# Late gates computed ahead of the placing and mapped together with the ids; idle rows scattered ahead of the zeros for dropped rows

## The edit

VectorE now computes the gates and splits them into three parts inside late_ranks, after the kept rows are known and ahead of late_place, and writes all five carried values in one product. TensorE maps ids and gates in one multiplication of 40 columns in place of 16 and 24, and late_gates is gone from it, with the small mapping of the idle rows that are kept. VectorE reads the gates right after the ids, and late_end is gone. The exponential for the late gates moves on ScalarE ahead of copy_x of job 9. The idle rows are scattered with the ids that they were gathered by, kept or not, and the twelve scatters of zeros wait until those have landed and come after. Not shown are the allocations of tiles and semaphores that are no longer used, the number of chained steps (89 to 87) and the removal of LAST_AT; carried2 now holds NV = 5 values.

```diff
@@ -92,11 +92,10 @@
 
 IDLE_AT = (G + 1) * E
 PASS_AT = IDLE_AT + (G + 1) * SPLIT
-LAST_AT = 64
 LATE_AT = 96
 NP = 3
 LATE = 2
-BODY_STEPS = 89
+BODY_STEPS = 87
 
 
 def program(nc, q_cols, k_cols, k_rows, v_rows, w_route, moe_w1, moe_w2, moe2_w1, moe2_w2, capacity, consts, out):
@@ -182,8 +178,7 @@
         leaves = sb("leaves", [P, G])
         kept8 = sb("kept8", [P, G, E], BF16)
         count8 = sb("count8", [P, E])
-        carried2 = sb("carried2", [P, G, NID, E], BF16)
-        carried2_g = sb("carried2_g", [P, G, NV - NID, E], BF16)
+        carried2 = sb("carried2", [P, G, NV, E], BF16)
         ps_g = ps("ps_g", [P, 512], ctx)
 
         def last_hot(i, g):
@@ -570,7 +563,7 @@
             def scatter_idle(e):
 
                 nc.gpsimd.indirect_dma_start(
-                    out=out, out_offset=bass.IndirectOffsetOnAxis(ap=idle_out_id[:, e:e + 1], axis=0),
+                    out=out, out_offset=bass.IndirectOffsetOnAxis(ap=idle_id[:, e:e + 1], axis=0),
                     in_=idle_yo[:, e], in_offset=None,
                     bounds_check=N - 1, oob_is_err=False).then_inc(idle_stored, 16)
 
@@ -615,14 +608,14 @@
                 hold(pool, ids_ready[1], r + 1)
                 for job in late[0:3]:
                     gather_late(job)
-                hold(pool, dropped_found, r + 1)
-                for g in range(G):
-                    scatter_dropped(g)
-                win.read(r)
-                hold(pool, idle_out_ready, r + 1)
                 hold(pool, y_taken, late[0].n + 1)
                 for e in range(SPLIT):
                     scatter_idle(e)
+                win.read(r)
+                hold(pool, dropped_found, r + 1)
+                hold(pool, idle_stored, r * 32 + 32)
+                for g in range(G):
+                    scatter_dropped(g)
                 for e, job in enumerate(late):
                     if 1 <= e < E - 2:
                         hold(pool, turned, job.n + 1)
@@ -636,7 +629,6 @@
                 nc.gpsimd.drain()
                 for a in range(2):
                     hold(pool, next_free[a], r * 64 + 64)
-                hold(pool, idle_stored, r * 32 + 32)
                 hold(pool, dropped_stored, r * 192 + 192)
                 hold(pool, yo_free[0], r * 176 + 176)
                 hold(pool, block_scaled, r + 1)
@@ -813,6 +805,8 @@
                 relu(jobs[0], 1)
                 for this, nxt in zip(jobs, jobs[1:]):
                     if nxt.kind == 0:
+                        if nxt.at == E + 1:
+                            exp_late()
                         if nxt.at != E:
                             copy_x(nxt)
                         split(nxt, 2)
@@ -822,8 +816,6 @@
                         split(nxt, 3)
                         if nxt.at == E:
                             copy_y()
-                        if nxt.at == E + 1:
-                            exp_late()
                         if nxt.at == ALONE - 1:
                             split(jobs[ALONE], 0)
                         relu(nxt, 0)
@@ -975,15 +967,15 @@
 
                 nc.vector.tensor_tensor(dst[:], repeat(vals[:, :, NID:], 3, E), repeat(expert_of, 2, NV - NID), ALU.mult).then_inc(done, 1)
 
-            def find_ids(tb, ids, done, chain):
-
-                found = ps_e[:, 0:tb * NID * E].rearrange("p (t v e) -> p t v e", t=tb, v=NID)
+            def find_ids(tb, ids, done, chain, nv=NID):
+
+                found = ps_e[:, 0:tb * nv * E].rearrange("p (t v e) -> p t v e", t=tb, v=nv)
                 chain.step(nc.vector.tensor_scalar(found_id[:, 0:tb], found[:, :, 0], float(N), None, ALU.add))
                 nc.vector.tensor_tensor(ids[:], found_id[:, 0:tb], found[:, :, 1], ALU.add).then_inc(done, 1)
 
-            def find_gates(tb, dst, done, chain):
-
-                part = ps_e[:, 0:tb * (NV - NID) * E].rearrange("p (t v e) -> p t v e", t=tb, v=NV - NID)
+            def find_gates(tb, dst, done, chain, nv=NV - NID):
+
+                part = ps_e[:, 0:tb * nv * E].rearrange("p (t v e) -> p t v e", t=tb, v=nv)[:, :, nv - (NV - NID):]
                 chain.step(nc.vector.tensor_copy(gate_sum[:, 0:tb], part[:, :, 0]))
                 chain.step(nc.vector.tensor_tensor(gate_sum[:, 0:tb], gate_sum[:, 0:tb], part[:, :, 1], ALU.add))
                 nc.vector.tensor_tensor(dst[:], gate_sum[:, 0:tb], part[:, :, 2], ALU.add).then_inc(done, 1)
@@ -1164,7 +1156,10 @@
                 chain.put(nc.vector.tensor_tensor(rank2[:], rank2[:], offset[:], ALU.add))
                 chain.step(nc.vector.tensor_scalar(keep[:], rank_all[:], cap_now[:, 0:1], None, ALU.is_lt))
                 chain.step(nc.vector.tensor_tensor(kept8[:], hot10[:, :, 0:E], over_e(keep[:]), ALU.mult))
-                carry(carried2, 0, G, kept8, E).then_inc(carried_ready[1], 1)
+                gates(gate2, ex, chain, exp_done[1], r + 1)
+                gate_parts(gate2, chain)
+                nc.vector.tensor_tensor(carried2[:], repeat(vals[:], 3, E), repeat(kept8[:], 2, NV), ALU.mult
+                                        ).then_inc(carried_ready[1], 1)
 
             def late_place():
 
@@ -1176,14 +1171,6 @@
                 chain.done()
                 nc.vector.scalar_tensor_tensor(out=dropped[:], in0=keep[:], scalar=float(N), in1=leaves[:],
                                                op0=ALU.mult, op1=ALU.add).then_inc(dropped_found, 1)
-
-            def late_gates(chain):
-
-                gates(gate2, ex, chain, exp_done[1], r + 1)
-                gate_parts(gate2, chain)
-                carry_gates(carried2_g, hot10[:, :, 0:E], gates_carried[1])
-                chain.step(nc.vector.tensor_tensor(idle_kept[:], idle_in[:], repeat(keep[:], 2, SPLIT), ALU.mult))
-                carry(idle_last, 0, G, idle_kept, SPLIT).then_inc(idle_last_ready, 1)
 
             def late_windows(chain):
 
@@ -1199,14 +1186,6 @@
                 chain.put(nc.vector.scalar_tensor_tensor(out=offset[:], in0=leaves[:], scalar=final[:, 0:1], in1=offset[:],
                                                          op0=ALU.mult, op1=ALU.add))
                 chain.step(nc.vector.tensor_scalar(passes[:], passes[:], 1.0, None, ALU.add))
-
-            def late_end(chain):
-
-                dve.wait_ge(gates_mapped[1], r + 1)
-                find_gates(2, slot_gate1, gates_placed[1], chain)
-                part = ps_e[:, LAST_AT:LAST_AT + NID * SPLIT].rearrange("p (v e) -> p v e", v=NID)
-                chain.step(nc.vector.tensor_scalar(idle_found[:], part[:, 0], float(N), None, ALU.add))
-                nc.vector.tensor_tensor(idle_out_id[:], idle_found[:], part[:, 1], ALU.add).then_inc(idle_out_ready, 1)
 
             win = Windows(dve)
             with dve.Fori(0, win.reg) as r:
@@ -1262,18 +1241,17 @@
                 late_place()
                 split(jobs[E + 1], 2)
                 dve.wait_ge(slots_mapped[1], r + 1)
-                find_ids(2, slot_id1, ids_ready[1], chain)
+                find_ids(2, slot_id1, ids_ready[1], chain, NV)
+                find_gates(2, slot_gate1, gates_placed[1], chain, NV)
                 relu(jobs[E + 1], 0)
                 split(jobs[E + 1], 3)
                 relu(jobs[E + 1], 1)
                 late_dropped(chain)
-                late_gates(chain)
                 late_windows(chain)
                 for job in jobs[E + SPLIT:]:
                     if job.at == E + SPLIT:
                         split(job, 2)
                         relu(job, 0)
-                        late_end(chain)
                         split(job, 3)
                         relu(job, 1)
                         continue
@@ -1594,17 +1572,7 @@
 
                 pe.wait_ge(slots_ready[1], r + 1)
                 pe.wait_ge(carried_ready[1], r + 1)
-                map_slots(slots1, 2, carried2, NID * E, 0, slots_mapped[1])
-
-            def late_gates():
-
-                pe.wait_ge(gates_carried[1], r + 1)
-                pe.wait_ge(ids_ready[1], r + 1)
-                pe.wait_ge(idle_last_ready, r + 1)
-                for g in range(G):
-                    pe.matmul(ps_e[:, LAST_AT:LAST_AT + NID * SPLIT], idle_slots[:, g, :],
-                              idle_last[:, g].rearrange("p v e -> p (v e)"), start=(g == 0), stop=(g == G - 1))
-                map_slots(slots1, 2, carried2_g, (NV - NID) * E, 0, gates_mapped[1])
+                map_slots(slots1, 2, carried2, NV * E, 0, slots_mapped[1])
 
             pe.wait_ge(carried_ready[0], 1)
             win = Windows(pe)
@@ -1627,8 +1595,6 @@
                     if this.at == E - 1:
                         add_last(0)
                         last_logits()
-                    elif this.at == E + 1:
-                        late_gates()
                     elif this.at == E + 2:
                         win.read(r)
                     hidden(nxt, 1, (lambda: add_last(1)) if this.at == E - 1 else None)
```

(5 more changed lines are left out.)

## The program it belongs to

```python
# attention
for t in range(S):
    state = gamma * state + einsum('bhd,bhe->bhde', k[:, :, t], v[:, :, t])
    y[:, :, t] = scale * einsum('bhd,bhde->bhe', q[:, :, t], state)
# layer 1, for the rows with x @ w_skip > 0; the others stay as they are
e_idx = argmax(xc @ w_gate)
y[mask] = gate_w[mask, None] * (relu(xc[mask] @ w1[e]) @ w2[e])
out[do_compute] = xc + y
# layer 2
expert_idx = argmax(x @ w_gate); gate_w = softmax(x @ w_gate)[expert_idx]
for i in range(N):
    if counts[e] < capacity: disp[e, counts[e]] = x[i]; counts[e] += 1; keep[i] = True
y = einsum('ecf,efd->ecd', relu(einsum('ecd,edf->ecf', disp, w1)), w2)
out[i] = gate_w[i] * y[expert_idx[i], pos[i]] if keep[i] else 0
```

## The kernel as it stood

| | us |
|---|---|
| median of 3 runs | 389.05 (388.94 to 390.07) |
| the profiled execution's own time | 389.41 |
| its span | 387.6 |
| TensorE busy in the span | 375.0 (97%) |
| TensorE busy from 190 to 230 us | 40.00 |
| VectorE busy from 190 to 230 us | 25.76 |
| ScalarE busy from 190 to 230 us | 15.90 |
| GpSimd busy from 190 to 230 us | 21.95 |
| median from issue to landing, gathers issued from 200 to 262 us | 5.2 (3.6 to 8.6) |

### Profiler output for the unedited kernel

The page is one execution under the profiler, slowest core; times in us unless marked ns, Lnnn a source line. Parts: engine busy times, 40 slices in busy tenths (PEclk is TensorE's granted clock), DMA queues, the critical chain, the costliest instruction groups (busy, mean ns, idle before and its releaser), DMA issues.

```text
span 387.6 us, 7552 instructions
## 1 busy us (share of the span) xinstructions
PE 375.0 (97%) x2864; PEld 340.0 (88%) x2864; DVE 267.3 (69%) x518; ACT 171.2 (44%) x218; POOL 99.6 (26%) x82
## 2 busy tenths in 40 slices
PE   4999999999999999999999999999999999999994
PEld 3888888788899899989989989989989899898983
DVE  2877778574999899999786748564484636647350
ACT  2344543515335424543442556545444655446410
POOL 1020000230432234142606888603022130020202
PEclk9999999999999999999999999999999999999999
DMA  7999999289999999999802289977566466330100
GB/s 272 355 378 381 340 340 324 60 279 413 390 387 390 391 372 381 340 335 340 326 1 88 82 293 306 346 276 272 179 241 248 155 261 207 141 137 0 54 0 36
DMA packets 56675, 98.04 MB, mean 253 GB/s; under 512 B 8628, under 2 KB 20788, under 8 KB 56512
## 3 DMA queue, kind: packets, MB, share of 16 engines
q1 hardware_dynamic: 46480, 82.90, 60.2%
q0 software_dynamic: 5088, 11.05, 8.5%
q10 hardware_dynamic: 5072, 3.61, 3.1%
HBM read 89.58 MB, written 12.68 MB: 264 GB/s over the span
## 4 chain that ended last, share of the span: by engine, by line
PE 94%; ACT 1%; DMA 1%; issue 1%; DVE 1%; POOL 0%; SPq 0%; ACTq 0%; DVEq 0%; POOLq 0%
PE ps_h L1487 40%; PE ps_y L1522 31%; PE ps_s L1323 4%; PE ps_u L1335 3%; PE ps_o L1378 3%; PE ps_r L1391 3%; PE ps_y L1534 3%; PE ps_t L1456 3%; PE ps_o L1370 2%; DMA table<-in_consts 1%; PE ps_h L1311 1%; PE ps_e L1447 1%; ACT w_hi L752 0%; POOL out L586 0%; PE ps_t L1574 0%
## 5 line engine op out<-in xcount | busy, mean ns | idle before, releaser
L1023 DVE TENSOR_TENSOR w_lo<-raw,w_hi 128x2048 fp32r<-128x2048 f32 x48 | 109.4, 2289 | 22.1 <-ACT w_hi L752 21.6
L752 ACT CAST w_hi<-raw 128x2048 fp32r<-128x2048 f32 x48 | 90.6, 1902 | 7.6 <-PE ps_y L1522 6.0
L1487 PE MATMUL ps_h<-x_f,raw 128*128 128x128 f32 x768 | 88.9, 276 | 0.8 <-ACT x_f L757 0.8
L1487 PEld LDWEIGHTS ps_h<-x_f,raw 128*128 128x128 f32 x768 | 87.9, 192 | 1.9 <-issue 1.0
L1522 PE MATMUL ps_y<-w_hi,h_hi 128*128 128x512 f32 x176 | 71.4, 406 | 0.0
L1034 DVE SCALAR_TENSOR_TENSOR h_lo<-ps_h,h_hi 128x512 fp32r<-128x512 f32 x48 | 33.2, 691 | 55.3 <-ACT h_hi L761 55.1
L761 ACT ACTIVATE h_hi<-ps_h 128x512 fp32r<-128x512 f32 x48 | 28.7, 598 | 93.0 <-PE ps_h L1487 93.0
L1522 PE MATMUL ps_y<-w_hi,h_lo 128*128 128x512 f32 x176 | 69.0, 392 | 0.0
L1522 PE MATMUL ps_y<-w_lo,h_hi 128*128 128x512 f32 x176 | 68.7, 390 | 0.0
L542 POOL DMA_INDIRECT xg<-x_rows,slot_id x22 | 32.1, 1457 | 132.1 <-DVE slot_id L982 58.4
L1522 PEld LDWEIGHTS ps_y<-w_hi,h_lo 128*128 128x128 f32 x176 | 33.0, 188 | 7.3
(11 more groups left out here) (198 smaller groups left out, 413.0 us busy)
## 6 DMA issues: line engine op xcount, KB each, us to landing
raw<-in_moe_w SPq DMA_DIRECT2D x64, 1024.0 KB, 7.6
q_t<-in_q_cols SPq DMA_DIRECT2D x16, 192.0 KB, 6.1
k_t<-in_k_cols SPq DMA_DIRECT2D x16, 192.0 KB, 6.2
x_rows<-rows ACTq DMA_DIRECT2D x8, 384.0 KB, 5.0
k_in<-in_k_rows SPq DMA_DIRECT2D x15, 192.0 KB, 6.3
v_in<-in_v_rows SPq DMA_DIRECT2D x15, 192.0 KB, 6.4
w_wide<-w_next SPq DMA_DIRECT2D x1, 2048.0 KB, 15.7
table<-in_consts SPq DMA_DIRECT2D x3, 192.0 KB, 5.1
```

The lines of the kernel that those rows point to most:

```text
L752: nc.scalar.copy(w_hi[c], raw[:, 4 * job.par + c, :]).then_inc(hi_done[c], 1)
L1023: nc.vector.tensor_tensor(w_lo[c], raw[:, 4 * job.par + c, :], w_hi[c].bitcast(F32), ALU.subtract).then_inc(lo_done[c], 1)
L1487: last = pe.matmul(dst, wt[:, kk * QF + fb * P:kk * QF + (fb + 1) * P], xt[:, kk, :], start=(kk == 0 and z == 0), stop=(kk == KD - 1 and z ...
```

## Expected

TensorE, busy for 40.00 of 40 us from 190 to 230 us, was taken to set the end; 0.83 us off it, perhaps 0.1 us more, gave 388.2 us, with a range of 387.4 to 389.5 us.

## Timing with the edit

About level: a run takes 0.29% less time than it did.

The changed kernel takes 388.21 us (median of 10 runs, 387.51 to 388.76) against 389.02 us for the kernel before (10 runs, 388.33 to 390.27). The ratio is 0.9971 with a 95% interval of 0.9959 to 0.9983, so the change wins about 0.3%: 0.81 us by the medians.

What follows compares the result with a forecast made beforehand.

Steps and rivals of the forecast that it cites:

- What leaves TensorE: On TensorE's chain: the idle rows' small mapping, 0.28 us, and the gates' mapping, 0.61 us, go; unbroken stream perhaps 0.1 us more.
- The term for the wider map: On TensorE, one map of 40 columns was estimated at 0.65 us, against 0.59 us for the mapping of the ids.
- The sum: On TensorE: 0.28 + 0.59 + 0.61 - 0.65 = 0.83 us less, perhaps 0.1 us more for an unbroken stream.
- The margin at the map of the late ids: VectorE's slots come at about 203.8 us; TensorE takes them up at 204.04 us, so about 0.2 us is spare.
- The ids and the first late gather: Behind the weight split, ids come about 1.3 us later; gather starts at about 207.2, lands by 210.8 to 212.4 us.
- The zeros for dropped rows: On GpSimd, they end some 8 us later, in front of job 13's gather, which has slack before 260 us.
- The named way to a slower kernel: A gather lands late (8.6 us was seen), TensorE stands about 3 us at 212.7 us; the kernel takes 391.2 us.

## Afterwards

### Why the prediction was right

The forecast was 388.2 us, 0.2% less, most likely within 0.3%. Measured were 388.21 us against 389.02 us, and a ratio of 0.9971 (0.9959 to 0.9983). The gain of 0.29% lies at the edge of "within 0.3%", and its interval reaches from 0.17% to 0.41%: which side of 0.3% it is on isn't settled by these runs, and the agreement of the time to 0.01 us is in part luck. The main cause is this: TensorE is the engine that sets the end, busy for 40.00 of 40 us where the change acts (190 to 230 us), and the change takes about 1.0 us of matmuls off it. With the 36 small matmuls and the old order of the stores (the zeros for dropped rows ahead of the idle rows) put back, and all else left as changed, the kernel took 389.36 us, ratio 1.0006 (0.9992 to 1.0019) to the kernel before. With the order of the stores put back alone it took 388.19 us, as the changed kernel does, and the kernel before with the new order alone took 389.42 us, ratio 1.0002 (0.9988 to 1.0015).

Point by point:

- What leaves TensorE. Forecast were 0.28 + 0.61 us of small maps, less what a wider map costs, estimated at 0.06 us (0.65 in place of 0.59 us), plus perhaps 0.1 us for an unbroken stream of matmuls. Measured: the map of 40 columns took 0.60 us, so widening it cost 0.01 us, and the stretch over the first product of job 10 (the first late job) fell from 8.13 to 7.14 us, which is the 0.89 us of maps and 0.10 us for the break. The term for the wider map was 0.05 us too high; columns were nearly free here, 0.60/24 = 25.0 ns for a matmul of 40 and 0.59/24 = 24.6 ns for one of 16. The Trainium skill, in "TensorE: Matmul & The Clock Gate", section "Back-to-back issue gap", gives a floor of about 25 ns for matmuls of 1 to 64 columns at the full clock. An estimate from that figure is 24 x 25 ns = 0.60 us for the map of 40 columns, and the trace agrees with 0.60 us.
- The sum: 0.83 to 0.93 us were forecast. The chain from the start of the late map to the last scatter shortened from 180.27 to 179.21 us, 1.06 us, of which 0.98 us are the terms above and 0.08 us are spread over later pieces (two halves of output products took 2.75 and 2.73 us in place of 2.77 us each) and have no cause that was tested. The medians give 0.81 us.
- The margin at the map of the late ids: the longer route on VectorE was said to leave about 0.2 us before TensorE takes up the slots (the one-hot matrix that the map multiplies). This was mis-sized. By the measure of the forecast, the start of the map on the chain of waits, it left 203.56 - 203.00 = 0.56 us, and 0.40 us up to the first matmul on the timeline. The gates and their parts took VectorE 199.99 - 198.49 = 1.50 us and not 1.61, and three more carried values cost 0.66 - 0.36 = 0.30 us and not up to 0.46; the product of two values had taken 0.36 us. With 1.96 us more work on VectorE ahead of the slots, TensorE waited for 1.45 us and the kernel took 389.65 us. So the margin is real, and half a microsecond more on VectorE would have used it up.
- The ids and the first late gather: forecast 1.3 us later, at 207.2 us. This step was mis-sized too. VectorE's last step to the ids started at 205.32 us against 204.88 us, and with 0.48 us by which the whole changed trace runs earlier that is 0.92 us later. The slots came 203.00 - 201.71 + 0.48 = 1.77 us later and not 2.1 us, which is 0.3 of the 0.4 us by which the forecast was off. The ids were delayed by less than the slots because VectorE had been idle in the kernel before, for 0.24 us ahead of the split of weights that stands between slots and ids and for 0.43 us behind it. The gather started at 206.37 us and landed 2.3 us ahead of its turn.
- The zeros for dropped rows: forecast to end some 8 us later, ahead of the gather for job 13, which was said to have slack before 260 us. The 8 us were wrong: the zeros ended at 248.03 us against 233.00 us, 15.0 us later. What counts for TensorE is job 13's gather, and as the two stores of idle rows no longer stand between it and the zeros, it was delayed by less: the first started at 248.33 us against 239.12 us, 9.2 us later. It didn't hold the changed kernel up. But the slack is smaller than the prediction made it sound. Its second gather landed by 255.6 us for a turn at 259.16 us in the changed kernel; with the 36 matmuls back on TensorE and the new order kept (389.28 us), the zeros started 1.1 us later because the idle stores took longer to land, their issues took 1.0 us more and the issue of the first gather 1.7 us more, the second gather took 6.8 us to land in place of 5.9 us, and in that profile TensorE stood idle for 0.49 us at job 13.
- The named way to a slower kernel, a first late gather that lands late, didn't happen in a profile: the gathers of job 10 landed 3.5 to 3.6 us after their issue, and never near the 8.6 us seen later in the kernel. The DMA engines were busy for 0.23 of the time from 206 to 210 us in the changed kernel, and for 0.89 from 230 to 270 us.

### What to carry to other kernels

Where one engine is busy all the time, price a change by what it takes off that engine, and then look for the place where the moved work can make it wait: here 1.0 us of matmuls was the gain, and half a microsecond of margin at the slots was what kept it. Merging small maps on TensorE paid by the count of matmuls and not by their columns, for the 16 to 40 columns that were measured here. When a store is made to wait for another to land ahead of a queue of loads, the margin of those loads has to be counted with a slow landing (7.24 us with the 36 matmuls put back, 2.8 and 5.9 us in the changed kernel), not with the usual one.

### What the runs showed of the hardware

From 200 us on, an indirect DMA that GpSimd begins to issue while VectorE is splitting a chunk of weights (the subtraction that makes w_lo) ends 0.84 to 0.93 us after that split is done, with one exception told below; one that it issues at another time takes 0.97 to 1.04 us. VectorE and GpSimd in the changed kernel, from their timelines:

```profile
228.38 2.29 DVE L1015 TENSOR_TENSOR w_lo<-raw,w_hi 128x2048 fp32r<-128x2048 f32 x1 [4.29 <-ACT w_hi L744]
```

```profile
228.12 0.98 POOL L572 DMA_INDIRECT out<-zero,dropped  x1 [0.30 <-issue]
229.40 2.12 POOL L572 DMA_INDIRECT out<-zero,dropped  x1 [0.31 <-issue]
```

The same place in the kernel with the 36 matmuls put back alone, VectorE and then GpSimd:

```profile
229.19 2.29 DVE L1015 TENSOR_TENSOR w_lo<-raw,w_hi 128x2048 fp32r<-128x2048 f32 x1 [4.29 <-ACT w_hi L744]
```

```profile
229.25 3.09 POOL L572 DMA_INDIRECT out<-zero,dropped  x1 [0.30 <-issue]
```

In the first, the split ends at 230.67 us and the issue at 231.52 us; in the second at 231.48 and 232.34 us. An issue that starts 0.06 us after the split begins takes 3.09 us, one that starts 1.02 us after it 2.12 us; one that had started 0.26 us ahead of it, at 228.12 us, took 0.98 us. The split takes 2.28 or 2.29 us either way. The exception is in the kernel before with the new order of the stores: an issue that starts 0.02 us after the split begins takes 0.98 us, and that split 2.35 us.

```profile
228.79 2.35 DVE L1023 TENSOR_TENSOR w_lo<-raw,w_hi 128x2048 fp32r<-128x2048 f32 x1 [4.29 <-ACT w_hi L752]
```

```profile
228.81 0.98 POOL L579 DMA_INDIRECT out<-zero,dropped  x1 [0.30 <-issue]
```

So a small shift of TensorE and VectorE against GpSimd decides whether an issue takes one microsecond or three; it moved GpSimd's queue by a microsecond with the 36 matmuls put back and helped to use up the slack of job 13's gather. The Trainium skill, in "SBUF — State Buffer", section "Who interferes with whom", says that a VectorE instruction with two inputs in SBUF contends with a GpSimd instruction that reads SBUF, and calls the shared ports an exclusive lock. The split has two such inputs, and the rows agree where the split comes first. Where GpSimd comes first they show no such hold: the split that began at 228.38 us, 0.26 us into an issue, took its usual 2.29 us. No run here changed the split to prove the cause.
